# One softmax job per head: a head's denominators, inverses and scalings wait for all seven of its column blocks

**Profiler page.** The page is one execution under the profiler, slowest core; times in us unless marked ns, Lnnn a source line. Parts: engine busy times, 40 slices in busy tenths (PEclk is TensorE's granted clock), DMA queues, the critical chain, the costliest instruction groups (busy, mean ns, idle before and its releaser), DMA issues.

```text
span 1013.6 us, 15938 instructions
## 1 busy us (share of the span) xinstructions
PE 985.9 (97%) x5936; PEld 939.1 (93%) x5936; DVE 443.5 (44%) x959; ACT 271.2 (27%) x826; POOL 138.2 (14%) x167
## 2 busy tenths in 40 slices
PE   8888889999999999999999999999999999999998
PEld 6777778999999999999999999999999999999997
DVE  7899998544343343333456422223223223223222
ACT  5777775331121121211244301101101001002001
POOL 4666666310000000000022100000000000000000
PEclk9899999999999999999999999999999999999999
DMA  5555439000000000000043200000000000000000
GB/s 155 147 144 143 125 99 320 1 1 1 1 1 0 0 0 0 0 0 0 2 131 131 79 1 1 32 1 1 31 0 6 25 0 19 13 0 31 0 0 31
DMA packets 30267, 42.31 MB, mean 42 GB/s; under 512 B 2592, under 2 KB 12832, under 8 KB 30240
## 3 DMA queue, kind: packets, MB, share of 16 engines
q1 hardware_dynamic: 30240, 41.95, 13.7%
HBM read 37.22 MB, written 4.72 MB: 41 GB/s over the span
## 4 chain that ended last, share of the span: by engine, by line
PE 85%; DVE 7%; issue 4%; ACT 2%; DMA 1%; POOL 0%; DVEq 0%; SPq 0%
PE bank L600 30%; PE bank L537 20%; PE bank L556 20%; PE bank L618 15%; ACT prob L654 2%; DVE row_max L841 1%; DVE row_den L857 1%; DVE neg_max L831 1%; DVE neg_max L848 1%; DVE row_max L824 1%; DVE qk_down L817 1%; DMA w_loaded<-in_moe_w_in_dram 1%; DVE x_all L892 0%; DVE row_max L839 0%; DVE row_inv L862 0%
## 5 line engine op out<-in xcount | busy, mean ns | idle before, releaser
L600 PE MATMUL bank<-x_parts,w_slot 128*128 128x384 f32 x1728 | 311.8, 335 | 0.0
L600 PEld LDWEIGHTS bank<-x_parts,w_slot 128*128 128x128 f32 x1728 | 303.0, 188 | 5.7
L537 PE MATMUL bank<-x_parts,w_slot 128*128 128x384 f32 x1152 | 215.2, 336 | 0.0
L556 PE MATMUL bank<-g_parts,w_slot 128*128 128x384 f32 x1152 | 213.2, 334 | 0.0
L537 PEld LDWEIGHTS bank<-x_parts,w_slot 128*128 128x128 f32 x1152 | 201.9, 189 | 0.2 <-issue 0.2
L556 PEld LDWEIGHTS bank<-g_parts,w_slot 128*128 128x128 f32 x1152 | 200.9, 188 | 0.0
L1027 DVE TENSOR_TENSOR g_full<-bank,g_full 128x384 f32<-128x384 f32 x72 | 40.2, 558 | 314.4 <-PE bank L600 314.1
L618 PE MATMUL bank<-w_slot,g_parts 128*128 128x512 f32 x648 | 160.5, 393 | 0.0
L618 PEld LDWEIGHTS bank<-w_slot,g_parts 128*128 128x128 f32 x648 | 120.6, 188 | 22.5
L789 ACT ACTIVATE g_full<-bank 128x384 f32<-128x384 f32 x72 | 35.4, 492 | 370.6 <-PE bank L600 370.6
L752 ACT ACTIVATE g_full<-bank 128x384 f32<-128x384 f32 x96 | 47.3, 492 | 274.4 <-PE bank L537 264.8
(11 more groups left out here) (71 smaller groups left out, 652.0 us busy)
## 6 DMA issues: line engine op xcount, KB each, us to landing
w_loaded<-in_moe_w_out_dram SPq DMA_DIRECT2D x28, 256.0 KB, 4.2
v_win<-in_v_dram SPq DMA_DIRECT2D x16, 320.0 KB, 4.2
qk_t<-in_k_dram SPq DMA_DIRECT2D x16, 288.0 KB, 4.4
qk_t<-in_q_dram SPq DMA_DIRECT2D x32, 144.0 KB, 4.6
v_four<-in_v_dram SPq DMA_DIRECT2D x16, 288.0 KB
out_dram<-out_rows SPq DMA_DIRECT2D x18, 256.0 KB, 2.1
w_loaded<-in_moe_w_in_dram SPq DMA_DIRECT2D x16, 256.0 KB, 4.6
w_loaded<-in_moe_w_gate_dram SPq DMA_DIRECT2D x12, 256.0 KB, 2.7
```

The source lines that it names most:

```text
L537: mm = pe.matmul(bk[:, 0:T1], w[:, kk, :], x1_parts[:, part, kk, :], start=(kk == 0 and a == 0), stop=(kk == KC - 1 and a == 2))
L556: mm = pe.matmul(bank[B_ACC1 + m][:, 0:T1], w[:, m * P:(m + 1) * P], g1_parts[:, j % GB, part, :], start=(j == 0 and a == 0), stop=(j == N ...
L600: mm = pe.matmul(bank[base + c % 2][:, 0:T2], w[:, kk, :], x2_parts[:, part, kk, :], start=(kk == 0 and a == 0), stop=(kk == KC - 1 and a ...
```

**Old kernel.**

| what | before |
| --- | --- |
| time, median of 3 runs | 1015.34 us (1013.96 to 1016.18) |
| span of the profiled execution | 1013.6 us |
| PE busy, whole span | 985.9 us (97%) |
| DVE / ACT / POOL busy, whole span | 443.5 / 271.2 / 138.2 us |
| 100 to 140 us (attention), of 40.00 us: PE / PEld / DVE / ACT / POOL busy | 34.04 / 29.92 / 37.26 / 29.02 / 27.33 us |
| PE clock granted from 100 to 140 us, share of full speed | 1.00 |

**Reference program.**

```python
q_d, k_d, v_d = (t.reshape(B, H, 144, 4, D).mean(axis=3) for t in (q, k, v))
out_up = np.repeat(sm_attn(q_d, k_d, v_d), 4, axis=2)      # full attention at a quarter of the length
scores = (q @ k.T) / sqrt(D)
scores = np.where(abs(pos_i - pos_j) < 4, scores, -1e9)    # a narrow band at full length
attn = exp(scores - rowmax(scores))
attn = attn / (sum(attn) + 1e-9)
x = out_up + attn @ v                                      # (2304, 512) after the heads are joined
h = x @ w_in;  x = (h - tanh(h)) @ w_out                   # first MLP, inner width 2048
out = (sigmoid(x @ w_gate) * (x @ w_val)) @ w_out2         # second MLP, inner width 1536
```

**Patch.** Before, a unit had four softmax jobs: job 0 and 1 were the four full columns of head 0 and of head 1, job 2 and 3 the three mixed columns of each. Each job had its own denominator, inverse and scaling, and jobs 0 and 1 could go ahead after the 4th and the 8th exponential of the unit. Now a unit has two jobs, one for each head: one denominator and one inverse over seven columns, one scaling of the five band blocks and one of the two 72-row blocks. The job of head 0 waits for the 11th exponential of the unit, that of head 1 for the 14th. TensorE's turns wait for the new counts; the orders on TensorE and ScalarE are as they were.

```diff
--- before.py
+++ after.py
@@ -366,16 +366,11 @@
             def scale_rows(view, inv, n, width):
                 return pool.tensor_tensor(view, view, inv.unsqueeze(2).broadcast_to([view.shape[0], n, width]), ALU.mult)
 
-            def normalise(u, job):
-
-                hh = job % 2
-                pool.wait_ge(s_inv, 4 * u + job + 1)
+            def normalise(u, hh):
+                pool.wait_ge(s_inv, 2 * u + hh + 1)
                 col = hh * COLS
-                if job < 2:
-                    scale_rows(prob[:, hh * NB:hh * NB + FULL, :], row_inv[:, col:col + FULL], FULL, P).then_inc(s_norm, 1)
-                else:
-                    scale_rows(prob[:, hh * NB + FULL:hh * NB + NB, :], row_inv[:, col + FULL:col + NB], 1, P).then_inc(s_norm, 1)
-                    scale_rows(prob_d[:, 2 * hh:2 * hh + 2, :], row_inv[0:HALF, col + NB:col + COLS], 2, SD).then_inc(s_norm, 1)
+                scale_rows(prob[:, hh * NB:(hh + 1) * NB, :], row_inv[:, col:col + NB], NB, P).then_inc(s_norm, 1)
+                scale_rows(prob_d[:, 2 * hh:2 * hh + 2, :], row_inv[0:HALF, col + NB:col + COLS], 2, SD).then_inc(s_norm, 1)
 
             def low_part(i):
 
@@ -384,10 +379,8 @@
                 pool.tensor_tensor(low, loaded, high.bitcast(F32), ALU.subtract).then_inc(s_wlo_in, 1)
 
             def unit_steps(half, par, chunk):
-                for job in range(2):
-                    normalise(2 * half + par, job)
-                for job in range(2, 4):
-                    normalise(2 * half + par, job)
+                for hh in range(2):
+                    normalise(2 * half + par, hh)
                 if chunk is not None:
                     low_part(2 * chunk)
                 value_sums(half, par)
@@ -447,7 +440,7 @@
             def turn_probs(u, hh):
                 bk = bank[B_PT + hh]
 
-                pe.wait_ge(s_norm, 6 * u + 1 + hh)
+                pe.wait_ge(s_norm, 4 * u + 1 + 2 * hh)
                 for i in range(FULL):
                     mm = pe.transpose(bk[:, i * P:(i + 1) * P], prob[:, hh * NB + i, :], ident[:, :])
                 mm.then_inc(s_pturned, 1)
@@ -457,7 +450,7 @@
 
                 wait(pe, s_x, 2 * u - 1 + hh)
 
-                pe.wait_ge(s_norm, 6 * u + 4 + 2 * hh)
+                pe.wait_ge(s_norm, 4 * u + 2 + 2 * hh)
                 pe.transpose(bk[:, 0:P], prob[:, hh * NB + FULL, :], ident[:, :])
                 for c in range(2):
                     for a in range(2):
@@ -847,19 +840,16 @@
                 dve.wait_ge(s_max, 6 * u + (4, 6)[hh])
                 dve.tensor_tensor(neg_max[:, lo:hi], row_max[:, lo:hi], scales[:, :], ALU.mult).then_inc(s_neg, 1)
 
-            def job_cols(job):
-                col = (job % 2) * COLS
-                return slice(col, col + FULL) if job < 2 else slice(col + FULL, col + COLS)
-
-            def denominators(u, job):
-
-                dve.wait_ge(s_exp, 14 * u + (4, 8, 11, 14)[job])
-                dve.tensor_scalar(row_den[:, job_cols(job)], row_sum[:, job_cols(job)], EPS, None, ALU.add).then_inc(s_den, 1)
-
-            def inverses(u, job):
-
-                dve.wait_ge(s_den, 4 * u + job + 1)
-                dve.reciprocal(row_inv[:, job_cols(job)], row_den[:, job_cols(job)]).then_inc(s_inv, 1)
+            def head_cols(hh):
+                return slice(hh * COLS, (hh + 1) * COLS)
+
+            def denominators(u, hh):
+                dve.wait_ge(s_exp, 14 * u + (11, 14)[hh])
+                dve.tensor_scalar(row_den[:, head_cols(hh)], row_sum[:, head_cols(hh)], EPS, None, ALU.add).then_inc(s_den, 1)
+
+            def inverses(u, hh):
+                dve.wait_ge(s_den, 2 * u + hh + 1)
+                dve.reciprocal(row_inv[:, head_cols(hh)], row_den[:, head_cols(hh)]).then_inc(s_inv, 1)
 
             def low_x(s, i):
 
@@ -911,30 +901,26 @@
                     band_bias(nxt, 1)
                     if cur is not None:
                         copy_mixed(cur, 1)
-                    denominators(nxt, 0)
                     mixed_max(nxt, 0, 0)
-                    inverses(nxt, 0)
                     mixed_max(nxt, 0, 1)
                     mixed_max(nxt, 1, 0)
                     mixed_bias(nxt, 0)
                     mixed_max(nxt, 1, 1)
-                    denominators(nxt, 1)
                     mixed_bias(nxt, 1)
-                    inverses(nxt, 1)
                 if ahead is not None:
                     averages(*ahead, QUERIES)
                 elif nxt is not None:
                     low_x(0, 0)
                 if nxt is not None:
-                    denominators(nxt, 2)
-                    inverses(nxt, 2)
+                    denominators(nxt, 0)
+                    inverses(nxt, 0)
                 if ahead is not None:
                     averages(*ahead, KEYS)
                 elif nxt is not None:
                     low_x(0, 1)
                 if nxt is not None:
-                    denominators(nxt, 3)
-                    inverses(nxt, 3)
+                    denominators(nxt, 1)
+                    inverses(nxt, 1)
                 if cur is not None:
                     write_x(cur, p, token)
                 if chunk is not None:
```

**Effect.** Run time went up by 2.4%.

The time after is 1039.21 us (median of 4 runs, 1038.2 to 1042.13) against 1015.76 us before in the same comparison: a ratio of 1.0242, 95% interval 1.0224 to 1.0261, or 23.5 us slower. The profiled execution has a span of 1040.3 us (before 1013.6).

The account below looks back on a forecast made before the run. It took a loop through the engines as the bound: 5.1 + (4.3 less 0.2) + 0.4 + 0.3 + 1.3 gave 11.2 us a unit against 9.1. The extra 2.1 over 16 units gave 33 us: 1048 us, range 1036 to 1061.

Parts of the forecast that it names:

- the sign: Whole kernel: the change makes it slower, given a 94% chance.
- The direction and its reason: Attention: head 0's full-block turn, 3.2 us after the unit's first exponential, must wait for the 11th; extra 2.1 us a unit.
- the loop of before: Attention before the change: a loop through scores, maxima, exponentials, inverse, scaling and turn already set the 9.1 us a unit.
- The terms behind the exponentials: Head 0's job: accumulator read, denominator and inverse start 0.4 us, inverse to scaling 0.3, scaling of five blocks 1.3.
- First exponential to the end of the 11th: ScalarE's exponentials in a unit: 4.3 us, less some 0.2 of waiting.
- From there to the scaling: After the 11th exponential: accumulator read, denominator and start of inverse about 0.4 us, then inverse to scaling 0.3.
- The scaling of five blocks until the turn: GpSimd's scaling for head 0: about 1.3 us, estimated from 1.04 for four blocks and 0.40 for one.
- from the turn to the next first exponential: Head 0's turn to the next unit's exponentials: 5.9 us before, 5.1 after 0.8 of TensorE idle closes up.
- the prediction's own rule of 16 units: Attention: the extra 2.1 us a unit all lies on the loop and is paid in 16 units.
- The 33 us of its sum: Attention's total loss: 11.2 us against 9.1 a unit, the extra 2.1 us over 16 units.
- The rival: VectorE sets the loop, turn has slack: 0.7 us less a unit, 11 in all, 1004 us; faster 4%, within 0.2% 2%.

**Why the prediction was right on the sign and the range, and where its sum was off.**

**The main cause.** The change starts the scaling of a head's four full blocks only when all of the head's exponentials are done. TensorE's turn of these blocks waits for it. Behind the turn of head 0 stand, in TensorE's order, the next unit's band scores, the turn of head 1 and the turn of the mixed blocks, which ScalarE has to copy before it starts the next unit's exponentials. So the lateness closes a loop: turn of head 0, TensorE's work up to the mixed turn, ScalarE's copies, exponentials, inverse, scaling, turn. That loop takes 10.23 us a unit against 9.15 before. It is shown by the kernel that kept all four jobs with all of their operations and only started them late: 1039.17 us, ratio 1.0243, against 1.0242 for the change. The merging itself gave and cost next to nothing.

**The direction and its reason held.** The prediction said that the turn of head 0, 3.2 us behind the unit's first exponential, would be held back past the 11th, and that all of this lies on the path. After the change TensorE is idle for 2.58 us before each such turn, released by GpSimd's scaling, and the turns' groups show 45.5 us of such idle time in the whole span.

**The premise that failed: the loop of before.** The prediction said that before the change, too, the bound was a loop through the turn and the scores behind it. The trace of before does not bear that out:

```profile
107.61 1.05 PE L430 MATMUL bank<-qk_t 128*128 128x128 f32 x8
...
110.46 0.82 DVE L892 TENSOR_TENSOR x_all<-bank,x_down 128x344 f32 x2
...
111.11 0.32 PE L461 MATMUL bank<-ident,prob 128*128 128x128 f32 x1 [0.66 <-DVE x_all L892]
...
111.20 0.68 DVE L824 TENSOR_REDUCE row_max<-bank 128x4 f32<-128x512 f32 x1
...
111.47 1.27 POOL L360 TENSOR_TENSOR v_four<-v_four 72x512 f32<-72x512 f32 x1
...
111.91 0.85 DVE L831 TENSOR_SCALAR neg_max<-row_max 128x4 f32<-128x4 f32 x1
```

Head 0's band scores were done at 108.66 (107.61 + 1.05), and VectorE came to their maximum at 111.20, 2.5 us later, without having stood idle. The chain of releasers from 98 to 126 us runs through VectorE and the first exponentials of ScalarE, and through neither TensorE nor GpSimd. So VectorE set the pace of before and the turn had slack. The change used that slack up before it cost anything: the turn moved from 3.18 to 5.77 us behind the unit's first exponential, 2.59 us later, and the unit became about 1.1 us longer.

**The terms behind the exponentials held.** First exponential to the end of the 11th: 4.1 forecast, 3.85 measured. From there to the scaling 0.7 forecast, 0.61 measured. The scaling of five blocks until the turn: 1.3 forecast, 1.31 measured. The Trainium skill (TensorE: Matmul & The Clock Gate, section "Architectural detail: the array is 16× 32×32, not 1× 128×128") says that ScalarE and VectorE take their queues strictly in order; the trace agrees, as in the kernel in which only head 0 was one job VectorE stood idle 0.64 us at head 1's denominator with the averages queued behind it.

**The term that was mis-sized: from the turn to the next first exponential.** The prediction took 5.9 us from the rows of before, let 0.8 us of TensorE's idle time close up, and put 5.1. It measured 4.46. Of the 5.9 us, 1.45 closed up, not 0.8: before, VectorE had 37.3 of 40 us of work and reached head 0's maximum late, behind the store of x, and TensorE's matmuls of the mixed turn waited 0.66 us for that store (the 0.8 us are the idle time of its weight loads). After, VectorE is early and itself waits 0.56 us for the scores; the first exponential, at 141.10, follows right behind ScalarE's copies of the turned mixed blocks, the last of which started at 140.81. The new wait let the older waits on the loop close up on all engines, not only on TensorE. With that and two smaller terms (0.25 and 0.1 us) the unit became 1.08 us longer, where 2.1 was forecast.

**What was missing from the sum: TensorE's clock.** The prediction had no term for it. The new wait of 2.58 us leaves the clock at the full level in most units and at half of it in some: the granted clock was 0.50 from 102 to 108 us and 0.61 from 114 to 118, and the two units from 102 to 126 us took 12.9 and 11.6 us in place of 10.2. With nine matmuls of zeros in the place of that wait the clock was 1.00 in the same stretches and the time 1034.15 us, ratio 1.0195 against 1.0242: 4.8 us of the loss was the clock's. The Trainium skill (the same page, section "What's actually happening" of Part 1) says that the throttled state is the default and that activity of the engine releases it; the trace agrees with both directions, as the clock fell behind waits and the added work kept it up.

**Why the time lay in the range all the same.** Partly by luck. With a unit 1.08 us longer, the prediction's own rule of 16 units would have given 17 us and 1033 us, below its range of 1036 to 1061. The 33 us of its sum were 40% more than the 23.5 measured, and terms that it did not have made up part of the difference. In the profiled runs the first turn comes 3.4 us later and the end of the attention 0.5, and the fifteen periods between are 23.0 us longer. Of these, 16.2 are the steady 1.08 us a unit. The other 6.8 are units longer than the steady ones: after, three with the clock low (5.3), the second and third (1.8), the first and the last (2.7), less 3.0 for such units before. So the time, 1039 us, lay in the lowest part of the range.

**The rival.** The strongest way to a faster kernel was that VectorE sets the loop and gains from four small operations less a unit. Its premise held, as shown above: VectorE set the pace of before, and the turn had slack. Its conclusion did not, as the turn came 2.59 us later and the slack was smaller than that. VectorE has 64 instructions fewer (959 to 895), as forecast, but only 1.0 us less of busy time in all, and it now waits for scores and exponentials. The kernel that kept these operations and started them late took the same time as the change, so they are worth nothing once the loop runs through the late turn. What they would be worth with the early start, where VectorE sets the pace, no run shows.

**Which head.** The prediction let the loop run through head 0. With the clock held, a kernel with only head 1 late took 1031.27 us and one with head 0 late (and head 1 behind it) 1033.86, where both late took 1034.15 and neither 1014. Head 1's late turn alone costs 17 of the 20 us, as both turns stand in TensorE's one order ahead of the mixed turn; head 0's lateness on top of it adds 3. What head 0's late turn costs alone no run isolates.

**The slow units at the start.** From the second turn of head 0 to the fourth (27.20 to 49.50 us) the period after was 11.15 us at the full clock, and 11.1 with the wait filled, so the clock is not the reason. The trace places the difference of 0.92 us: from the turn at 27.20 to the next first exponential at 32.58 it is 5.38 us in place of 4.46, and ScalarE stands idle for 0.81 of it until the bias, which VectorE makes late behind an operation on a weight slot of 3.37 us (last section).

**What stays open.** Why the clock falls behind some of the equal waits of 2.58 us and not behind others was not tried. With only head 0 in one job the kernel took 1061.41 us, and 1033.86 us once VectorE's wait for head 1 and TensorE's wait were taken out and GpSimd's order changed; how the 27.5 us divide between the three was not taken apart. The first turn, 3.4 us later after the change, was not followed up.

**What to carry to other kernels.**

Before merging small operations into one, look who waits for the first part of the result: the price is not the operations but the distance from "first part ready" to "all ready", less the slack that the consumer had, and it is paid every round if that consumer stands in front of the next round's work in its engine's order (here 2.59 us later, 1.08 us a unit). To cost a later wait in a loop of several engines, follow the loop anew from releaser to releaser, and drop every old wait on it, not only those of the engine where the new one appears; then ask whether the longest wait of TensorE grows, as the clock can take more (here 4.8 us of 23.5). An early job that no longer serves anyone can do harm: its wait holds up what stands behind it on its engine.

**What the runs showed of the hardware that I had not expected.**

- The clock was on the whole lower where TensorE's waits were longer. With 0.5 us of wait before each turn of head 0 (the change with the wait filled) the mean granted clock from 20 to 180 us was 0.99; with 2.58 us it was 0.96 and with 2.34 us (all four jobs late) 0.95, and few units were hit; with 3.1 to 3.2 us (only head 0 late) 0.84, and the clock fell in every unit. The change took 1039 us and the kernel with only head 0 late 1061 us; the longer waits and the clock both have their part in that. Before the change the mean was 0.97; one drop stood behind a wait of 2.94 us (granted clock 0.50 from 30 to 34 us).
- VectorE and GpSimd get in each other's way. VectorE's bias and denominator operations take 0.14 to 0.17 us, but 0.37 to 1.14 us where they start while GpSimd is at work, and then end as GpSimd's operation ends: before, 111.91 + 0.85 against 111.47 + 1.27, and after, 139.17 + 1.14 against 139.01 + 1.26. In the kernel before, all 50 of them up to 170 us that took over 0.25 us ended within 0.06 us of the end of a GpSimd operation, and so did all 29 after. Before the change they stood on VectorE's path.
- The same is seen at the tensor_tensor on a 128x512 weight slot: 0.68 or 0.69 us is the median of all 40, but the two of the first rounds took 1.23 and 2.25 us before and 3.37 us both times after. All four ended 0.54 or 0.55 us after the end of GpSimd's own operation on a weight slot. In the two cases after, three GpSimd operations without a pause between them had to end first; GpSimd's next operation (L360) then took 1.71 or 1.72 us in place of 1.27. No run moved either engine's work to test it. The rows, before and then after:

```profile
36.16 2.25 DVE L900 TENSOR_TENSOR w_slot<-w_loaded,w_slot 128x512 fp32r<-128x512 f32 x1
...
36.59 1.27 POOL L384 TENSOR_TENSOR w_slot<-w_loaded,w_slot 128x512 fp32r<-128x512 f32 x1
```

```profile
28.02 3.37 DVE L890 TENSOR_TENSOR w_slot<-w_loaded,w_slot 128x512 fp32r<-128x512 f32 x1
...
28.95 0.66 POOL L367 TENSOR_TENSOR prob_d<-prob_d,row_inv 72x288 f32<-72x288 f32 x1
...
29.57 1.27 POOL L379 TENSOR_TENSOR w_slot<-w_loaded,w_slot 128x512 fp32r<-128x512 f32 x1
...
32.58 0.37 ACT L647 ACTIVATE prob<-bank,neg_max 128x128 f32<-128x128 f32 x1 [0.81 <-DVE neg_max L824]
```
